# Block sums of v for two of eight head pairs: a VectorE reduction and a transpose instead of selector products

### Which function is being tuned?

```python
def _attn_ref(q, k, v):
    B, H, S, D = q.shape
    block, window = (32, 16)
    nb = S // block
    scale = 1.0 / np.sqrt(D)
    k_sum = k.reshape(B, H, nb, block, D).max(axis=3)
    v_sum = v.reshape(B, H, nb, block, D).mean(axis=3)
    scores_l = scale * np.matmul(q, k.transpose(0, 1, 3, 2))
    pos = np.arange(S)
    mask_l = np.abs(pos[:, None] - pos[None, :]) < window
    scores_s = scale * np.einsum('bhsd,bhnd->bhsn', q, k_sum) + np.log(block)
    scores_all = np.concatenate([np.where(mask_l, scores_l, -1e9), scores_s], axis=-1)
    a = np.exp(scores_all - np.max(scores_all, axis=-1, keepdims=True))
    a = a / (np.sum(a, axis=-1, keepdims=True) + 1e-09)
    return np.matmul(a, np.concatenate([v, v_sum], axis=2))

def _moe_ref(x, w_in, w_spatial, b_spatial, w_out):
    h = np.maximum(x @ w_in, 0.0)
    u, v = np.split(h, 2, axis=-1)
    v_n = (v - mean(v)) / np.sqrt(var(v) + 1e-06)
    v_s = np.einsum('ts,bsd->btd', w_spatial, v_n) + b_spatial[None, :, None]
    return (u * v_s) @ w_out

def _moe2_ref(x, w_in, conv_w, w_out):
    h = np.maximum(x @ w_in, 0.0)
    gate = sigmoid(conv over tokens with 3 taps of h)
    return (h * gate) @ w_out
```

### Which lines change?

For pairs 6 and 7 the fillers "vs" and "vp" go. Instead v also comes laid out by feature (`vT`, 128 features x 768 tokens, 384 KB for a pair), one load for each of the two pairs into one buffer; VectorE sums blocks of 32 tokens in slots 18 and 21 and copies the 24 sums beside a zeroed gap; a filler "vt" in slots 19 and 22, one TensorE transpose, brings them to partitions, and ScalarE copies them with the scale 1/32 to `vsum`. GpSimd spreads them one slot later than before (i = 20 and 23). Pairs 0 to 5 are as before.

```diff
--- before.py
+++ after.py
@@ -20,7 +20,7 @@
 BLOCK, WINDOW, TQ = 32, 16, 64
 
 
-def attention_mixer_program(nc, qT_in, kT_in, vw_in, w_in, wsT_in, b_spatial, woT_in, w_in2, cw_in2, w_out2,
+def attention_mixer_program(nc, qT_in, kT_in, vw_in, vT_in, w_in, wsT_in, b_spatial, woT_in, w_in2, cw_in2, w_out2,
                             out):
     fp32 = mybir.dt.float32
     f32r = mybir.dt.float32r
@@ -61,6 +61,7 @@
     QB = 3 * BLOCK // 16
     WARM = 15
     SLOTS = NG + 5
+    FIRST_VT = 6
 
     ctx = ExitStack()
     with ctx:
@@ -84,10 +85,10 @@
             sb(name, [128, most], u8)
             return found
 
-        vw, vs_s, vsum, ks, A_raw, wo2r0, A_l, wo2l0 = overlay(
+        vw, vs_s, vsum, ks, vT, vT_sums, A_raw, wo2r0, A_l, wo2l0 = overlay(
             "space_w",
             [("vw", [KA, NVB, NT, 2 * D], fp32), ("vs_s", [128, 2, 2 * D], fp32), ("vsum", [128, 2, 2 * D], fp32),
-             ("ks", [128, 2, NB], fp32)],
+             ("ks", [128, 2, NB], fp32), ("vT", [128, S], fp32), ("vT_sums", [128, 2, KA], fp32)],
             [("A_raw", [128, 7, 2, 512], fp32), ("wo2r0", [128, 2 * DM], fp32)],
             [("A_l", [128, 7, 2, 512], f32r), ("wo2l0", [128, 2 * DM], f32r)])
 
@@ -199,6 +200,7 @@
         pool_set, kpads, mask_ready, identf_ready, asel_ready, psel_ready, eps_ready = (
             sem("pool_set"), sem("kpads"), sem("mask_ready"), sem("identf_ready"), sem("asel_ready"),
             sem("psel_ready"), sem("eps_ready"))
+        vT_in_done, vT_set, vT_reduced, vT_summed = sem("vT_in"), sem("vT_set"), sem("vT_reduced"), sem("vT_summed")
         floor_ready, vw_clear = sem("floor_ready"), sem("vw_clear")
         ring_done, ks_ready, vs_ready, vsum_ready = (
             sem("ring_done"), sem("ks_ready"), sem("vs_ready"), sem("vsum_ready"))
@@ -231,8 +233,11 @@
         fills_at = {i: [] for i in range(SLOTS)}
         for p in range(NP):
             at = GP * p - 1 if p >= 2 else 3 * p
-            fills_at[at].append(("vs", p))
-            fills_at[at + 1].append(("vp", p))
+            if p < FIRST_VT:
+                fills_at[at].append(("vs", p))
+                fills_at[at + 1].append(("vp", p))
+            else:
+                fills_at[GP * p + 1].append(("vt", p))
 
         for i, m, c in ((10, 0, 0), (12, 1, 0), (13, 0, 1), (15, 1, 1), (16, 0, 2), (18, 1, 2)):
             fills_at[i].append(("piece", m, c))
@@ -252,7 +257,7 @@
 
         def bank_no(n):
             if n < ATT:
-                return 2 if seq[n][0] in ("vs", "vp") else sum(u[0] not in ("vs", "vp") for u in seq[:n]) % 2
+                return 2 if seq[n][0] in ("vs", "vp", "vt") else sum(u[0] not in ("vs", "vp", "vt") for u in seq[:n]) % 2
             return (2 + n - ATT) % 8
 
         def pT_count(n):
@@ -264,7 +269,7 @@
 
             return {(0, 0): A11, (1, 0): A12, (1, 1): A22}.get((f // 2, n))
 
-        empties = {"vs": vs_ready, "vp": vsum_ready, "v": v_relu, "u": u_ready, "s": biased}
+        empties = {"vs": vs_ready, "vp": vsum_ready, "vt": vsum_ready, "v": v_relu, "u": u_ready, "s": biased}
         count, freed, before_it = {}, [], []
         in_bank = {3: (xl_ready, NG - 1), 4: (max_ready, GT * NG), 5: (max_ready, GT * NG), 6: pT_count(NG - 1),
                    7: (xl_ready, NG)}
@@ -402,6 +407,11 @@
                 if p >= 2:
                     sp.wait_ge(k_in[p % NQB], 16 * (p // NQB + 1))
                 load_v(p)
+                if p >= FIRST_VT:
+                    if p > FIRST_VT:
+                        sp.wait_ge(vT_reduced, p - FIRST_VT)
+                    sp.wait_ge(q_in[p % NQB], 16 * (p // NQB + 1))
+                    sp.dma_start(vT[:, :], vT_in[p]).then_inc(vT_in_done, 16)
                 if 2 <= p < 2 + KC:
                     sp.wait_ge(q_in[p % NQB], 16 * (p // NQB + 1))
                     load_wi(p - 2)
@@ -494,7 +504,7 @@
                 pool.wait_ge(vsum_ready, p + 1)
                 if p >= NVB:
                     pool.wait_ge(pv_done, GP * (p - NVB + 1))
-                pool.wait_ge(norm_done, GP * p + 2 if p == 1 else GP * p + 1)
+                pool.wait_ge(norm_done, GP * p + 2 if p == 1 or p >= FIRST_VT else GP * p + 1)
                 for h in range(2):
                     g.tensor_copy(vw[block_sums(h), p % NVB, h * HT:(h + 1) * HT, :],
                                   vsum[block_sums(h), p % 2, :].unsqueeze(1).to_broadcast([NB, HT, 2 * D])
@@ -526,7 +536,7 @@
                 pi = P[:, n % NP_, :, :]
                 g.tensor_tensor(out=pi, in0=pi, in1=rinv[:, n * GT:(n + 1) * GT].unsqueeze(2).to_broadcast([128, GT, KA]),
                                 op=ALU.mult).then_inc(norm_done, 1)
-                if i in (1, 5) or i >= 2 * GP and i % GP == 1:
+                if i in (1, 5) or i >= 2 * GP and i % GP == (1 if i // GP < FIRST_VT else 2):
                     spread_sums(i // GP)
                 for _ in range(wi_at.get(i, 0)):
                     split_wi(*wi_parts.pop(0))
@@ -574,11 +584,12 @@
                 src = out_of_ring(u)
                 if u[0] == "vs":
                     a.activation(vs_s[:, u[1] % 2, :], src[:, 0:2 * D], ACT.Copy).then_inc(vs_ready, 1)
-                elif u[0] == "vp":
+                elif u[0] in ("vp", "vt"):
                     p = u[1]
                     if p >= 2:
                         act.wait_ge(vw_ready, 2 * (p - 1))
-                    a.activation(vsum[0:KA, p % 2, :], src[0:KA, 0:2 * D], ACT.Copy).then_inc(vsum_ready, 1)
+                    a.activation(vsum[0:KA, p % 2, :], src[0:KA, 0:2 * D], ACT.Copy,
+                                 scale=1.0 if u[0] == "vp" else 1.0 / BLOCK).then_inc(vsum_ready, 1)
                 elif u[0] == "W":
                     _, f, n = u
                     a.activation(A_raw[:, a_block(f, n), f % 2, :], src[:, :], ACT.Copy).then_inc(Wraw_ready, 1)
@@ -783,6 +794,8 @@
             vv.memset(eps[:, :], 1e-6).then_inc(eps_ready, 1)
             vv.memset(rsum[:, :, 1:2], 1e-9).then_inc(floor_ready, 1)
 
+            for i in range(2):
+                vv.memset(vT_sums[:, i, NB:KW], 0.0).then_inc(vT_set, 1)
             for i in range(NVB):
                 vv.memset(vw[block_sums(1), i, HT:NT, :], 0.0).then_inc(vw_clear, 1)
 
@@ -803,6 +816,17 @@
                 b, m = divmod(t, SC6)
                 vv.tensor_scalar(vraw[b][:, m, :], vraw[b][:, m, :], mv[:, t, 0:1], rstd[:, t:t + 1],
                                  ALU.subtract, ALU.mult).then_inc(vn_ready, 1)
+
+            def value_sums(p):
+                if p >= FIRST_VT + 2:
+                    dve.wait_ge(vsum_ready, p - 1)
+                dve.wait_ge(vT_in_done, 16 * (p - FIRST_VT + 1))
+                vv.tensor_reduce(out=vT_sums[:, p % 2, 0:NB], in_=vT[:, :].rearrange("p (n s) -> p n s", s=BLOCK),
+                                 op=ALU.add, axis=AX.X).then_inc(vT_reduced, 1)
+                dve.wait_ge(vT_reduced, p - FIRST_VT + 1)
+                if p < FIRST_VT + 2:
+                    dve.wait_ge(vT_set, 2)
+                vv.tensor_copy(vT_sums[:, p % 2, KW:KA], vT_sums[:, p % 2, 0:NB]).then_inc(vT_summed, 1)
 
             key_maxima(0)
             for i in range(SLOTS):
@@ -814,6 +838,8 @@
                     vv.tensor_copy(pT[:, n % 2, :], PTB[0:KA, :]).then_inc(pT_dve, 1)
                 if i % GP == 2 and i // GP + 1 < NP:
                     key_maxima(i // GP + 1)
+                if i % GP == 0 and FIRST_VT <= i // GP < NP:
+                    value_sums(i // GP)
                 if i >= 5:
                     n = i - 5
                     p, r = divmod(n, GP)
@@ -1153,6 +1179,9 @@
                 elif what == "vp":
                     pe.wait_ge(vs_ready, u[1] + 1)
                     pe.wait_ge(psel_ready, 2)
+                elif what == "vt":
+                    pe.wait_ge(vT_summed, u[1] - FIRST_VT + 1)
+                    pe.wait_ge(vT_set, 2)
                 elif u == ("u", 0, 0, 0):
                     pe.wait_ge(wiu_split, KC)
                 elif u == ("v", 0, 0):
@@ -1179,6 +1208,8 @@
                             h, rows = at // HT, slice(0, window(at // HT).stop)
                             ins = t_.matmul(bk[32 * jq:32 * jq + 32, 0:2 * D], asel[rows, h, i, :],
                                             vw[rows, u[1] % NVB, at, :], start=(i == 0), stop=(i == 2))
+                elif what == "vt":
+                    ins = t_.transpose(bk[0:KA, 0:2 * D], vT_sums[:, u[1] % 2, :], ident[:, :])
                 elif what == "vp":
                     ins = t_.matmul(bk[0:KA, 0:2 * D], psel[:, :], vs_s[:, u[1] % 2, :],
                                     start=True, stop=True)
@@ -1349,7 +1380,7 @@
         return w.reshape(-1, 2, 128, w.shape[1]).transpose(0, 2, 1, 3).reshape(-1, 128, 2 * w.shape[1])
 
     conv = moe2_conv_w.reshape(moe2_conv_w.shape[0], -1, 128).transpose(2, 0, 1).reshape(128, -1)
-    return {"q": by_feature(q), "k": by_feature(k), "vw": v_win, "w_in": moe_w_in,
```

(1 more changed line is left out.)

### What did one profiled run look like?

The page is one execution under the profiler, slowest core; times in us unless marked ns, Lnnn a source line. Parts: engine busy times, 40 slices in busy tenths (PEclk is TensorE's granted clock), DMA queues, the critical chain, the costliest instruction groups (busy, mean ns, idle before and its releaser), DMA issues.

```text
span 336.4 us, 7117 instructions
## 1 busy us (share of the span) xinstructions
PE 326.8 (97%) x2838; PEld 294.1 (87%) x2838; DVE 221.4 (66%) x517; ACT 166.7 (50%) x411; POOL 125.8 (37%) x131
## 2 busy tenths in 40 slices
PE   4999999999999999999999999999999999999995
PEld 4778888888998899888999999999898989999884
DVE  4579877534309991155486886799997667857662
ACT  1588888656233132443801602776736355536532
POOL 7267878746609999600997000000000000000000
PEclk9999999999999999999999999999999999999999
DMA  7777785400312300153200000000000003100005
GB/s 228 178 247 239 263 266 179 172 2 3 72 55 74 105 25 2 35 189 121 93 0 3 0 0 0 3 0 2 0 0 2 0 0 127 62 0 3 1 0 188
DMA packets 9025, 24.72 MB, mean 73 GB/s; under 512 B 1184, under 2 KB 1184, under 8 KB 8992
## 3 DMA queue, kind: packets, MB, share of 16 engines
q1 hardware_dynamic: 8992, 24.26, 22.4%
HBM read 21.11 MB, written 3.15 MB: 72 GB/s over the span
## 4 chain that ended last, share of the span: by engine, by line
PE 94%; DMA 3%; POOL 1%; ACT 1%; DVE 1%; issue 0%; SPq 0%; DVEq 0%; POOLq 0%
PE bank L1130 26%; PE bank L1131 26%; PE bank L1132 26%; PE bank L1121 4%; PE bank L1088 3%; PE bank L1108 3%; DMA qT<-in_q 2%; PE bank L1180 2%; PE bank L1098 1%; PE bank L1215 1%; PE bank L1183 1%; DMA out<-obuf_most 1%; POOL vw L499 0%; ACT P L610 0%; DVE obuf_most L955 0%
## 5 line engine op out<-in xcount | busy, mean ns | idle before, releaser
L610 ACT ACTIVATE P<-P,nmax 128x120 f32<-128x120 f32 x96 | 36.7, 384 | 17.7 <-DVE nmax L846 17.6
L1131 PE MATMUL bank<-wo2l,hg_h 128*128 128x512 f32 x96 | 37.7, 393 | 0.0
L979 DVE SCALAR_TENSOR_TENSOR cbuf<-hbuf,cw,cbuf 128x768 f32<-128x768 f32 x32 | 32.4, 1014 | 7.6 <-ACT cbuf L699 7.3
L1130 PE MATMUL bank<-B_h,A_h 128*128 128x384 f32 x104 | 35.1, 338 | 0.0
L1132 PE MATMUL bank<-B_h,A_l 128*128 128x384 f32 x104 | 35.0, 337 | 0.0
L1132 PE MATMUL bank<-wsT_h,vn_l 128*128 128x384 f32 x96 | 32.1, 335 | 0.0
L1131 PE MATMUL bank<-wsT_l,vn_h 128*128 128x384 f32 x96 | 32.1, 335 | 0.0
L1130 PE MATMUL bank<-wsT_h,vn_h 128*128 128x384 f32 x96 | 32.1, 335 | 0.0
L527 POOL TENSOR_TENSOR P<-P,rinv 128x480 f32<-128x480 f32 x24 | 23.6, 986 | 20.1 <-DVE rinv L834 19.7
L846 DVE CUSTOM_DVE_ANT_0 P<-bank,mask 128x120 f32<-128x120 f32 x96 | 21.3, 278 | 11.7 <-PE bank L1098 11.2
L553 POOL TENSOR_TENSOR A_l<-A_raw,A_h 128x1024 fp32r<-128x1024 f32 x7 | 18.1, 2629 | 19.5 <-DVE A_raw L886 19.5
(11 more groups left out here) (145 smaller groups left out, 887.0 us busy)
## 6 DMA issues: line engine op xcount, KB each, us to landing
vw<-in_vw SPq DMA_DIRECT2D x16, 288.0 KB, 4.3
kT<-in_k SPq DMA_DIRECT2D x8, 384.0 KB, 5.1
qT<-in_q SPq DMA_DIRECT2D x8, 384.0 KB, 4.1
stage<-in_wsT SPq DMA_DIRECT2D x6, 384.0 KB, 3.0
out<-obuf_most SPq DMA_DIRECT2D x9, 256.0 KB, 2.3
stage<-in_w SPq DMA_DIRECT2D x4, 512.0 KB, 3.5
wo2r<-in_wo SPq DMA_DIRECT2D x4, 512.0 KB, 5.2
wi_most<-in_w_in SPq DMA_DIRECT2D x3, 512.0 KB, 5.1
```

The costliest lines, as they stand in the source:

```text
L610: a.activation(P[:, i % NP_, j, :], P[:, i % NP_, j, :], ACT.Exp, bias=nmax[:, c:c + 1], scale=-1.0, accum_out=rsum[:, c, 0:1]).then_inc(e ...
L979: vv.scalar_tensor_tensor(out=c, in0=h[:, t:t + S], scalar=cw[:, t * GC + gc:t * GC + gc + 1], in1=c, op0=ALU.mult, op1=ALU.add).then_inc( ...
L1130: t_.matmul(dst, lhs[0](c), rhs[0](c), start=first, stop=False, skip_group_check=more)
L1131: t_.matmul(dst, lhs[0](c), rhs[1](c), start=False, stop=False, skip_group_check=more)
```

### What were the times without the change?

| | |
|---|---|
| median of 3 runs | 336.26 us (334.77 to 337.28) |
| the profiled execution, its own time | 338.11 us |
| its span in the profile | 336.4 us |
| busy: PE (TensorE matmul) | 326.8 us, 97% |
| busy: DVE (VectorE) | 221.4 us, 66% |
| busy: ACT (ScalarE) | 166.7 us, 50% |
| busy: POOL (GpSimd) | 125.8 us, 37% |
| chain that ended last, by engine | PE 94%, DMA 3%, POOL 1%, ACT 1%, DVE 1% |
| granted TensorE clock, mean | 1.0 of full speed |

### Did it help?

Run time went down by 0.58%.

The changed kernel takes 334.30 us, the median of 22 runs, against 336.11 us of 22 runs of the kernel before beside it. The ratio is 0.9942, 95% interval 0.9925 to 0.9958, that is 1.4 to 2.5 us faster. The profiled execution has a span of 332.7 us against 336.4.

What follows compares the result with a forecast made beforehand. TensorE was taken as the limit: 0.65 + 0.80 + 2 x 0.21 - 2 x 0.10 = 1.67 us saved, so 336.26 - 1.7 = 334.6 us, 0.5% less, 8 times in 10 between 333.0 and 336.5.

Steps and rivals of the forecast that it cites:

- TensorE as the limit: Chain of waits from 50 to 100 us runs through TensorE alone, without a gap; what leaves its stream shortens the kernel.
- The selector product in slot 20, forecast 0.80 us: Slot 20: removing the group of selector products from TensorE gives its full 0.80 us.
- The placing product worth 0.21 and not the 0.41 of its row: Two placing products: each removal gives 0.21 us, since the dense product behind goes from 0.23 to 0.43 directly behind scores.
- The new transposes, forecast 0.10 us net each: Slots 19 and 22: one added transpose each, one instruction for the placing product's two, costing about 0.10 us net each.
- Slot 17, forecast 0.65 us: Selector products' 0.79 us go, transposes perhaps 0.14 quicker, but they wait for ScalarE to empty their bank; counted 0.65 us.
- VectorE's two reductions cost the chain nothing: Two reductions of 0.95 us each and small copies on VectorE, which idled 1.99 us in slot 18; expected off the chain.
- The rival: Slots 17 and 18: TensorE waits about one reduction each, 2 x 0.95 us plus late weights; near 337.0 us; no separate chance.
- The second load may hold the weights behind it back until slot 18 at no cost: Second 384 KB load delays the weights behind it until slot 18; they are needed from slot 22, so not on chain.

### Why was the prediction right?

The main cause: in the kernel before TensorE works without a gap between 52 and 80 us (busy 28.00 of 28 us), and slots 17 to 22 lie there, six turns of the attention's loop, measured from the first score product of slot 17 to that of slot 23. They lose 1.57 us once the selector products (slots 17 and 20) and the placing products (slots 18 and 21) of pairs 6 and 7 are gone. With them taken away and nothing put in their place these slots took 25.09 us against 26.66. The replacement costs 0.14 us of that, so the change has 25.23 us there, 1.43 less than before, and all that follows is the same to 0.1 us (252.2 and 252.3 us to the last output copy). The prediction was 334.6 us, 0.5% less; measured were 334.30 us and a ratio of 0.9942 (0.9925 to 0.9958).

That the time came so close is in part luck. The forecast sum was 1.67 us, and the six slots gave 1.43, chiefly since slot 17 was forecast 0.27 too high. The medians differ by 1.81 us, and no slot accounts for the other 0.38 (see the end of this section).

- **TensorE as the limit: right.** In every kernel tried the six slots moved by what was changed in TensorE's stream, up to the two waits named below.
- **The selector product in slot 20, forecast 0.80 us: right.** The slot fell from 5.49 to 4.69.
- **The placing product worth 0.21 and not the 0.41 of its row: right.** Slots 18 and 21 fell by 0.20 and 0.21. In these traces a dense product directly behind the scores takes 0.43 us, behind another dense product or behind the placing product 0.23, so taking the placing product away hands this on to the dense product behind it. The scores are 64x64 products, the dense ones 128x128. The Trainium skill, in "TensorEngine Tiling (Array Packing)", section "Key Properties", says that changing the tiling mode drains TensorE. These rows agree with that in direction, with 0.2 us beside it; no run here isolated the drain.
- **The new transposes, forecast 0.10 us net each: near.** The kernel without them took 0.14 us less in the six slots, 0.07 each.
- **Slot 17, forecast 0.65 us: mis-sized, 0.38 measured.** The step was that the transposes of the probabilities "can start near 54.8 rather than 55.33", plus some of the 0.14 by which they were to become quicker. The forecast saw rightly that the transposes of the probabilities, which follow the scores once the selector products are gone, wait for ScalarE to empty their bank. But 0.14 us pass between the end of that copy and the first transpose. And the transposes took 0.62 us, more than the 0.58 before and not the 0.44 that they take behind dense products: they now stand directly behind the scores, and an addition like the 0.2 us counted for the dense products was not counted for them. With ScalarE's two copies swapped in this slot the pause of 0.38 us went and the slot fell from 2.30 to 1.94 us, while the transposes stayed at 0.62. So the pause came from the wait for the bank, and the longer transposes did not.
- **VectorE's two reductions cost the chain nothing: right. The rival, that TensorE waits for about one reduction in each of slots 17 and 18 and the kernel ends near 337.0 us, fell.** Loads and reductions without any removal left the six slots at 26.66 us. A second reduction in each of the two slots cost 0.38 us in all, through ScalarE's later exponentials and the bank behind them in slot 19. There was room for one reduction in slot 18 and some 0.56 us more. The Trainium skill, in "VectorE: DVE Perf Modes", section "The perf-mode tier table (the rule you actually need)", has `tensor_reduce` at its slowest mode, 1x, for bf16 and for fp32. For 128x768 fp32 the traces show 0.94 us; no other type was run, so they do not test this.
- **The second load may hold the weights behind it back until slot 18 at no cost: right.** The first of these weights were issued 2.7 us after slot 18 began (57.01 against 54.29), before 0.9 us ahead of it (55.55 against 56.46). The stretch from slot 23 to the last output copy is 252.2 to 252.3 us in all traces.

What is not settled: the six slots account for 1.43 us, the timed runs say 1.81 by their medians and 1.4 to 2.5 by the interval. They are compatible, with 1.43 at the lower end. In the traces nearly all else lies ahead of slot 17, where the kernel waits for loads of q, k and v that land at other times in each execution: slot 17 began between 51.07 and 53.78 us, and at 54.90 in an execution of 339.25 us. The kernel with loads and reductions alone measured 335.38 us against 336.76, a ratio of 0.9952 (0.9922 to 0.9982), with no shorter slot. That 336.76 is the highest of three medians of the kernel before; the others are 336.11 and 335.83, the last from another chip. So either something in the additions shortens the part ahead of slot 17, or the ratios of that set carry scatter that their intervals do not cover. The kernel with the two copies swapped, in the same set, was also further below the kernel before (0.9903, 0.9869 to 0.9938) than its six slots explain (0.9947).

Two things speak for scatter. The further input alone, with room for its two tiles, changed nothing (0.9987, 0.9964 to 1.001). And the first added load was issued only at 49.31 us in the trace of the change, so up to there the change adds nothing but two small clearing instructions on VectorE. Against it: the four traces with the added loads began slot 17 at 51.07 to 52.87 us, the four without them at 52.54 to 54.90. The kernel with loads and reductions alone was not timed a second time, which would have decided it. Scatter is thus argued and not shown, and how much of the 1.81 us belongs to the change beyond the 1.43 stays open.

### What carries over to other kernels?

In a stretch where TensorE is without a gap, a removed product is worth the time from its start to the next product's start, less what the next product takes on by standing behind another neighbour (a product of 0.41 us gave 0.21 here); read that from a place in the trace where the two already stand together. Where the product removed was the only filler of a slot, look for the wait that it hid: here a copy on ScalarE kept 0.38 us, and swapping two copies gave 0.36 of it back. When a change is worth about as much as the loads at the start scatter, compare marks inside the trace (a slot's start to a later slot's start) besides whole times, and time a control again before you read its ratio.

### What did the runs show of the hardware that was not expected?

- Four fp32 transposes of 128x120 probabilities took 0.44 us behind dense 128x128 products, 0.58 behind the 96x32 selector products and 0.62 behind the 64x64 scores, with 0.38 us of idle time before them or none.
- The same kernel began its scores at 7.76 us in one execution and at 4.98 in another; in the first they waited 2.7 us for a load of q. Of these 2.8 us 1.2 were left at slot 17, which began at 53.78 and 52.54 us: the second execution waited 4.0 us for window tiles of v between 5 and 48 us, the first not at all.
